# Seven products for every chunk pair of stage 1, norms on four columns, and half of the low parts on GpSimd

### Which function is being tuned?

```python
def _attn_ref(q, k, v, tau):                       # N = 6016 tokens, C = 256
    qn = q / (np.linalg.norm(q, axis=1, keepdims=True) + 1e-06)
    kn = k / (np.linalg.norm(k, axis=1, keepdims=True) + 1e-06)
    s = kn.transpose(0, 2, 1) @ qn / tau            # 256 x 256
    s = s - s.max(-1, keepdims=True)
    a = np.exp(s)
    a /= a.sum(-1, keepdims=True) + 1e-09
    return (v @ a).astype(np.float32)
def _moe_ref(x, w_in, w_out):                       # d_ff = 2048
    h = np.maximum(x @ w_in, 0.0)
    return (h * h @ w_out).astype(np.float32)
def _moe2_ref(x, w_gate, w_val, w_out, rms_g):      # d_ff = 1536
    rms = np.sqrt(np.mean(x * x, axis=-1, keepdims=True) + 1e-06)
    xn = x / rms * rms_g
    g = xn @ w_gate
    silu = g * (1.0 / (1.0 + np.exp(-g)))
    return (silu * (xn @ w_val) @ w_out).astype(np.float32)
```

### Which lines change?

All eight pairs of stage 1's full tiles use seven products. The split operands (`right_hi`, `right_lo`, `right_sum`) get two slots each, one per parity of the pair. ScalarE squares the second chunk of four pairs and VectorE that of the four others (`DVE_SQUARES`). GpSimd makes the low parts of the first two sums (`firsts_low`), VectorE those of the other two. The sum of squares of a tile is copied from one row, written to memory and read back as 128 rows of four columns; root, reciprocal and refinement run on these, and the result goes through memory again to be spread over all partitions. The normalising product moves into the next tile. The combination on GpSimd is done in four instructions in place of six. Stage 2 uses the double slots too.

```diff
+NORM_COLS = 4
+DVE_SQUARES = (1, 3, 4, 5)
+            def spread_norms(t):
+                w = width1(t)
+                n = w // NORM_COLS
+                columns_of_row = norm_row[0:w].rearrange("(p j) -> p j", j=NORM_COLS)
+                sp.wait_ge(row_copied, t + 1)
+                sp.dma_start(sum_row[0:w].unsqueeze(0), rinv[0:1, 0:w]).then_inc(sums_written, 16)
+                sp.wait_ge(sums_written, 16 * (t + 1))
+                sp.dma_start(sum_col[0:n, :], sum_row[0:w].rearrange("(p j) -> p j", j=NORM_COLS)).then_inc(sums_spread, 16)
+                sp.wait_ge(refined, 4 * (t + 1))
+                sp.dma_start(columns_of_row, rinv_col[0:n, :]).then_inc(row_written, 16)
+                sp.wait_ge(row_written, 16 * (t + 1))
+                sp.dma_start(rinv[:, 0:w], norm_row[0:w].partition_broadcast(P)).then_inc(row_loaded, 16)
             def store_x(t):
+                spread_norms(t)
                 sp.wait_ge(x_normalised, DC * (t + 1))
...
+            def firsts_low(t, p):
+                slot = p % 2
+                pool.wait_ge(hidden_hi_done, F1 * t + 2 * p + 2)
+                pool.tensor_tensor(right_lo[:, slot, RAW:RAW + T2, :], right_sum[:, slot, T1:T2, :],
+                                   f32(right_hi[:, slot, RAW:RAW + T2, :]), ALU.subtract).then_inc(firsts_lo_done, 1)
             def tile1(t, buf):                       # GpSimd
                 first = PIECES_AT_ONCE * (t - 1) if known(t, PIECE_TILES + 1) else None
                 if not known(t, 2):
+                    firsts_low(t - 1, PAIRS1 - 1)
+                    normalise(t - 2)
+                firsts_low(t, 0)
+                firsts_low(t, 1)
+                if not known(t, 2):
                     combine1(t - 1)
+                firsts_low(t, 2)
                 rms_sums(t - 1)
+                firsts_low(t, 3)
+                ss_low(t - 1, pair1(t, 3) + 1)
+                if first is not None:
+                    split_piece(first)
+                firsts_low(t, 4)
                 x_low(TILE, t + 1, 1 - buf)
+                firsts_low(t, 5)
                 if first is not None:
-                    for n in range(first, first + PIECES_AT_ONCE):
-                        split_piece(n)
-                normalise(t - 1)
+                    split_piece(first + 1)
+                refine(t - 1)
+                firsts_low(t, 6)
...
+            def seven_pair(t, p, buf):               # ScalarE, every pair
+                s, n, slot, first = F1 * t + 2 * p, pair1(t, p), p % 2, known(t, 2) and p == 0
+                act.wait_ge(pre_ready, s + 1)
+                if first:
+                    act.wait_ge(hidden_done, F1)
+                    act.wait_ge(hidden_hi_done, F1)
+                else:
+                    act.wait_ge(first_squared, n)
+                    act.wait_ge(quarter_squared, n)
+                    act.wait_ge(raw_hi1_done, 2 * n - 1)
+                act.activation(act_out[:, 0, :], bank[2 * p % BANKS][:, :], ACT.Relu).then_inc(act_done, 1)
                 if not first:
+                    act.wait_ge(right_summed1, 4 * n - 2)
                 act.wait_ge(act_done, s + 1)
+                act.activation(right_raw[:, B12, :], act_out[:, 0, HALF_TILE:TILE], ACT.Square).then_inc(quarter_squared, 1)
+                if p == 3:
+                    y_square(t - 1)
                 if p == 4:
                     ss_high(t - 1)
+                act.wait_ge(pre_ready, s + 2)
+                if not first:
+                    act.wait_ge(second_squared, n)
+                    act.wait_ge(raw_hi1_done, 2 * n)
+                act.activation(act_out[:, 1, :], bank[(2 * p + 1) % BANKS][:, :], ACT.Relu).then_inc(act_done, 1)
+                act.wait_ge(act_done, s + 2)
+                if p not in DVE_SQUARES:
+                    act.activation(bank[(2 * p + 1) % BANKS][:, :], act_out[:, 1, :], ACT.Square).then_inc(second_squared, 1)
+                raw_high1(s, n, slot)
+                if p == 1 and known(t, 2):
+                    y_out1()
+                elif p == 1:
+                    m_out1(t - 1)
+                if p == 5:
+                    row_copy(t - 1, bank[1])
+                if p == 6:
+                    root(t - 1)
+                sums_high1(s, n, slot)
+                if p == 1:
+                    x_high(TILE, t + 1, 1 - buf)
...
             def seven_sums1(t, p):                   # VectorE, every pair
...
                 dve.tensor_tensor(total[T1], b12, b11, ALU.subtract).then_inc(right_summed1, 1)
+                if p in DVE_SQUARES:
+                    dve.wait_ge(act_done, s + 2)
+                    dve.scalar_tensor_tensor(out=second[:, :], in0=second[:, :], scalar=0.0, in1=act_out[:, 1, :],
+                                             op0=ALU.max, op1=ALU.mult).then_inc(second_squared, 1)
+                dve.wait_ge(second_squared, n + 1)
+                dve.tensor_tensor(total[T3], b22, b12, ALU.subtract).then_inc(right_summed1, 1)
...
+            def seconds_low1(t, p):
+                slot = p % 2
+                dve.wait_ge(hidden_hi_done, F1 * t + 2 * p + 2)
+                dve.tensor_tensor(right_lo[:, slot, RAW + T2:, :], right_sum[:, slot, T2:, :],
+                                  f32(right_hi[:, slot, RAW + T2:, :]), ALU.subtract).then_inc(hidden_lo_done, 2)
...
             def tile1(t, buf, last=False):           # TensorE
...
                     if p == 3:
-                        pe.wait_ge(raw_lo1_done, 2 * seven1(t, p + 1) + 2)
+                        pe.wait_ge(raw_lo1_done, 2 * (pair1(t, p + 1) + 1))
                         square_sum(t - 1, bank[1])
                     products1(t, p)
```

More of the change, by code:

```diff
@@ L49 @@
 A11, A12, A22, A21 = range(4)
-P1, P7, P2, P3, P4, EIGHTH, P5, P6, X = range(9)
+X, P1, P2, P3, P4, P5, P6, P7 = range(8)
 SLOTS = 4
@@ L73, in build @@
     xnT = nc.dram_tensor("normalised_x", (D, TOKENS), F32, kind="Internal").ap()
+    norm_row = nc.dram_tensor("norm_row", (TILE,), F32, kind="Internal").ap()
+    sum_row = nc.dram_tensor("sum_row", (TILE,), F32, kind="Internal").ap()
     q_blocks = q.rearrange("(p b) c -> p b c", b=BLOCKS)
@@ L104, in build @@
         g_col = sbuf("g_col", [P, DC])
-        sbuf("up_to_a_multiple_of_256_bytes", [P, 16])
+        norm_cols = sbuf("norm_cols", [P, 4, NORM_COLS])
+        sum_col, minus_half_mean, rms, rinv_col = [norm_cols[:, i, :] for i in range(4)]
         ones_r = sbuf("ones_r", [P, P], F32R)
@@ L120, in build @@
             left_raw2 = sbuf("left_raw2", [P, PAIRS2, 2, DC, P], F32, late)
+            m_copy = sbuf("m_copy", [P, 8, HALF_TILE], F32, late)
             left_sum2 = sbuf("left_sum2", [P, PAIRS2, 4, P], F32, late)
-            left_hi2 = sbuf("left_hi2", [P, PAIRS2, 4, P], F32R, late)
-            left_lo2 = sbuf("left_lo2", [P, PAIRS2, 4, P], F32R, late)
+        with ExitStack() as late:
+            sbuf("under_left_raw2", [P, PAIRS2, 2, DC, P], F32, late)
+            y_sq = sbuf("y_sq", [P, DC, TILE], F32, late)
+            rinv = sbuf("rinv", [P, TILE], F32, late)
+            ss_split = sbuf("ss_split", [P, TILE], F32R, late)
         wo1_hi = sbuf("wo1_hi", [P, 4, PAIRS1, P], F32R)
@@ L443, in left_sums1 @@
             def left_sums1():
-                quadrant = [wo1_quadrants[:, :, q, 0:PAIRS1 // 2:2, :] for q in range(4)]
+                quadrant = [wo1_quadrants[:, :, q, :, :] for q in range(4)]
                 total = [left_sum1[:, :, n, :].rearrange("p (h n) d -> p h n d", h=2) for n in range(4)]
@@ L454, in left_sums1, with combine @@
                 pool.tensor_tensor(total[S4], quadrant[A12], total[S2], ALU.subtract).then_inc(left1_summed, 1)
+            def combine(n):
+                m = m_copy
+                pool.tensor_tensor(m[:, P6, :], m[:, P6, :], m[:, P1, :], ALU.add).then_inc(m_folded, 1)
+                pool.wait_ge(m_folded, 2 * n - 1)
+                pool.tensor_tensor(m[:, X:P7 + 1:P7 - X, :], m[:, P5:P7 + 1:P7 - P5, :],
+                                   m[:, P6:P6 + 1, :].to_broadcast([P, 2, HALF_TILE]), ALU.add).then_inc(m_folded, 1)
+                pool.wait_ge(m_folded, 2 * n)
+                pool.tensor_tensor(y_quarters[:, 1:3, :], m[:, X:P7 + 1:P7 - X, :], m[:, P3:P4 + 1, :],
+                                   ALU.add).then_inc(y_combined, 1)
+                pool.tensor_tensor(y_quarters[:, 0:4:3, :], m[:, P1:P7 + 1:P7 - P1, :], m[:, P2:P5 + 1:P5 - P2, :],
+                                   ALU.add).then_inc(y_combined, 1)
@@ L591, in step1 @@
             def step1(f, w):
+                act.wait_ge(pre_ready, f + 1)
                 if f >= 2:
                     act.wait_ge(hidden_done, f - 1)
[L595 to L596 removed]
+                act.activation(act_out[:, f % 2, 0:w], bank[f % BANKS][:, 0:w], ACT.Relu).then_inc(act_done, 1)
+                act.wait_ge(act_done, f + 1)
                 if f >= SLOTS:
                     act.wait_ge(hidden_used, f - SLOTS + 1)
[L599 removed]
```

(130 more changed lines are left out.)

314 lines of the change are left out of this document (141 added, 173 removed).

### What did one profiled run look like?

How to read it: one execution, slowest core, us unless ns; L and a number is a source line. 1 busy time by engine, 2 the same in 40 slices (tenths; PEclk the granted TensorE clock), 3 DMA queues, 4 the chain that set the end, 5 groups by cost and what they waited for, 6 DMA issues and landing times.

```text
span 1142.9 us, 17594 instructions
## 1 busy us (share of the span) xinstructions
PE 1131.7 (99%) x6102; PEld 992.6 (87%) x6102; DVE 797.3 (70%) x1186; ACT 654.1 (57%) x994; POOL 382.4 (33%) x319
## 2 busy tenths in 40 slices
PE   9999999999999999999999899999999999999999
PEld 8898888888888888888887788888888888888898
DVE  6886777777767767767757666767667676776753
ACT  6767777777777777777644444434444443444443
POOL 0110565665545445545653011102111011110120
PEclk9999999999999999999999999999999999999999
DMA  9610101101101101001020101000010000100000
GB/s 369 243 47 1 60 2 65 42 24 66 37 1 38 34 4 37 28 10 38 21 99 1 56 19 38 19 19 18 18 37 18 18 18 18 37 18 14 20 4 30
DMA packets 21273, 48.19 MB, mean 42 GB/s; under 512 B 1888, under 2 KB 3936, under 8 KB 20832
## 3 DMA queue, kind: packets, MB, share of 16 engines
q1 hardware_dynamic: 20640, 46.93, 11.6%
q10 hardware_dynamic: 576, 0.52, 0.1%
HBM read 35.13 MB, written 12.32 MB: 42 GB/s over the span
## 4 chain that ended last, share of the span: by engine, by line
PE 94%; DVE 2%; DMA 2%; POOL 1%; ACT 1%; issue 1%; ACTq 0%; SPq 0%; DVEq 0%
PE bank L1127 18%; PE bank L1128 18%; PE bank L1129 18%; PE y_psum L1274 8%; PE y_psum L1272 8%; PE y_psum L1273 8%; PE y_psum L1300 3%; PE y_psum L1302 3%; PE y_psum L1301 3%; PE bank L1134 2%; DMA qk_raw<-k 1%; PE y_psum L1127 1%; PE y_psum L1129 1%; PE y_psum L1128 1%; DVE sq_sum L826 1%
## 5 line engine op out<-in xcount | busy, mean ns | idle before, releaser
L1103 DVE TENSOR_TENSOR right_raw<-bank,act_out 128x512 f32<-128x512 f32 x120 | 82.7, 690 | 115.8 <-PE bank L1129 110.7
L585 ACT ACTIVATE act_out<-bank 128x512 f32<-128x512 f32 (+1 forms) x192 | 112.5, 586 | 77.9 <-PE bank L1129 72.6
L1012 DVE TENSOR_TENSOR right_lo<-right_sum,right_hi 128x1024 fp32r<-128x1024 f32 x104 | 135.2, 1300 | 30.1 <-ACT right_hi L622 30.1
L402 POOL TENSOR_TENSOR x_lo<-x_raw,x_hi 128x512 fp32r<-128x512 f32 (+1 forms) x48 | 72.2, 1526 | 250.1 <-ACT x_hi L559 248.9
L1127 PE MATMUL bank<-x_hi,w_hi 128*128 128x512 f32 (+1 forms) x384 | 148.3, 386 | 0.1
L1128 PE MATMUL bank<-x_lo,w_hi 128*128 128x512 f32 (+1 forms) x384 | 148.2, 386 | 0.0
L1129 PE MATMUL bank<-x_hi,w_lo 128*128 128x512 f32 (+1 forms) x384 | 147.7, 385 | 0.0
L797 ACT ACTIVATE act_out<-bank 128x512 f32<-128x512 f32 x120 | 71.2, 595 | 110.3 <-PE bank L1129 110.3
L1272 PE MATMUL y_psum<-right_hi,left_hi 128*128 128x256 f32 x416 | 118.2, 284 | 0.0
L1273 PE MATMUL y_psum<-right_lo,left_hi 128*128 128x256 f32 x416 | 118.1, 284 | 0.0
L1274 PE MATMUL y_psum<-right_hi,left_lo 128*128 128x256 f32 x416 | 118.0, 284 | 0.0
(11 more groups left out here) (169 smaller groups left out, 2853.8 us busy)
## 6 DMA issues: line engine op xcount, KB each, us to landing
x_raw<-vT SPq DMA_DIRECT2D x11, 512.0 KB, 4.2
normalised_x<-y SPq DMA_DIRECT2D x11, 512.0 KB, 3.0
x_raw<-normalised_x SPq DMA_DIRECT2D x11, 512.0 KB, 3.7
outT<-y SPq DMA_DIRECT2D x11, 512.0 KB, 2.7
qk_raw<-q SPq DMA_DIRECT2D x9, 512.0 KB, 8.9
qk_raw<-k SPq DMA_DIRECT2D x9, 512.0 KB, 10.4
win_raw<-w_in SPq DMA_DIRECT2D x4, 512.0 KB, 11.5
qk_raw<-w_out SPq DMA_DIRECT2D x2, 1024.0 KB, 12.0
```

The costliest lines, as they stand in the source:

```text
L402: pool.tensor_tensor(x_lo[:, buf, c, 0:w], x_raw[:, c, 0:w], f32(x_hi[:, buf, c, 0:w]), ALU.subtract).then_inc(x_lo_done, 1)
L585: act.activation(act_out[:, f % 2, 0:w], bank[f % BANKS][:, 0:w], ACT.Relu).then_inc(act_done, 1)
L1012: dve.tensor_tensor(right_lo[:, RAW:, :], right_sum[:, :, :], f32(right_hi[:, RAW:, :]), ALU.subtract).then_inc(hidden_lo_done, 2)
L1103: dve.tensor_tensor(raw, halves(bank[2 * k + 1][:, :]), halves(act_out[:, k, :]), ALU.mult).then_inc(hidden_done, 1)
```

### What were the times without the change?

| | |
|---|---|
| median of 3 runs | 1145.4 us (1145.35 to 1147.63) |
| the profiled execution | 1144.74 us, span 1142.9 us |
| TensorE (PE) busy | 1131.7 us, 99% |
| VectorE (DVE) busy | 797.3 us, 70% |
| ScalarE (ACT) busy | 654.1 us, 57% |
| GpSimd (POOL) busy | 382.4 us, 33% |
| granted TensorE clock | 0.999 |

### What was predicted before the run?

TensorE was taken to bound the kernel in stage 1, with ScalarE's lag making it wait: 1145.4 - 9 (matmuls) - 4 (stage 2's entry) + 16 (waits) + 2 (root) = 1150 us, range 1135 to 1162.

### Did it help?

The edit cost 2.4% of the run time.

| | before | after |
|---|---|---|
| median | 1145.86 us | 1173.82 us |
| ratio | 1 | 1.0238, 95% interval 1.0212 to 1.0264 |
| span of the profiled execution | 1142.9 us | 1171.0 us |
| TensorE busy | 1131.7 us, 99% | 1136.0 us, 97% |
| VectorE busy | 797.3 us, 70% | 878.1 us, 75% |

A forecast was written before the change was run, and what follows sets the result against it.

The forecast's parts named there:

- The gain on TensorE: Stage 1, eleven tiles: four of eight pairs go from direct to seven-product, 44 x 0.2 = 9 us less on the path.
- The entry of stage 2: Reciprocals and wide refinements go, four small transfers come, the sum goes out two chunks earlier: 4 of 5.1 us back.
- The root waiting for small transfers behind a 512 KB load: In ScalarE's order the norms' root waits for two chained transfers: up to 1 us per tile, put at 2 us.
- the price of a seven-product pair: On ScalarE 4.6 to 4.7 us start to start, against TensorE's 5.23: only 0.5 us slack per pair, before the tile's extras.
- 1.1 to 1.8 us of wait in every tile: TensorE stands this long per tile in stage 1 because ScalarE's extras delay pair 4's low parts; about 16 us in all.
- The place of the wait: TensorE wants pair 4's low parts 5.2 us after its matmuls, ahead of the square sum, and stands there.
- The way back named in the forecast: Pair 4's lag stays under 2 us, TensorE hardly stands, about 1134 us; faster was given 0.33.

### Why was the prediction right in its way and wrong in its size?

**The gain on TensorE came as forecast.** Four direct pairs per tile, twelve 512-column matmuls 0.227 us apart, turned into 21 matmuls of 256 columns 0.12 us apart, were to bring 9 us. By start-to-start distances about 9.6 us went.

**The entry of stage 2 came out better.** 4 of a 5.1 us wait were to come back. All of it did: with its wait gone and the 1.5 to 2 us that the clock had cost behind it, the run was 7.1 us shorter from the last up projection of stage 1 on (about 0.4 of it matmuls). The reciprocal fell from 1.74 us twice to 0.17 us once.

**The root waiting for small transfers behind a 512 KB load, put at 2 us, did not show.** The trace of the whole run has one wait of ScalarE for such a transfer, of 0.3 us.

**The step that failed is the price of a seven-product pair.** The forecast put its turn on ScalarE and VectorE at 4.6 to 4.7 us, which left 0.5 us of slack against TensorE's 5.23. It had pair 4's low parts end 3.6 us after that pair's second relu, 6.3 us after the pair's matmuls, and TensorE wait 16 us in all. It had no term for what VectorE's low part takes beside GpSimd's. Measured were 5.3 us from pair 4's second relu to pair 5's, above TensorE's 5.23, and 4.2 us from the relu to the end of the low parts; the waits came to 27.6 us at that place. With GpSimd's half started later the same two stretches took 4.6 and 3.5 us, so the forecast's figures held without the collision. Half of the sums' low parts took 1.54 us on average and 1.82 most of the time, because VectorE and GpSimd start their halves at the same moment, both subtracting two tensors in SBUF, and VectorE's stands until GpSimd's 1.30 us are over. Half of the elements so took longer than all of them had in the kernel before (1.35 us).

**This collision is the main cause of the measured outcome.** With GpSimd's half started only after VectorE's, all work being the same, VectorE's took 0.69 us and the kernel 1161.6 us in place of 1173.8: 12 of the 28 us, and half of the 24 us by which the forecast of 1150 was off. With all four low parts back on VectorE, 1024 elements took 1.30 us and the kernel 1161.8 us. With GpSimd's half cut to four columns the kernel took 1154.9 us; the 7 us beyond fit GpSimd's load, whose later combination holds up ScalarE's squares (by up to 1.33 us in the trace of the kernel with the later start), but this is argued from the traces and not shown by a run. The Trainium skill, on the page "SBUF — State Buffer", section "Who interferes with whom", says that a VectorE instruction with two SBUF inputs contends with a GpSimd instruction that reads SBUF, and its rules for kernel authors say that the second to issue blocks until the first finishes; this case's trace agrees (1.82 us beside a 1.30 us instruction, 0.69 alone, and 0.68 for an instruction of that size with one input in PSUM).

**The first five tiles were priced like the others.** The forecast had 1.1 to 1.8 us of wait in every tile. The six later tiles waited 1.58 to 2.32 us, 11.5 in all; the first five waited 2.87 to 3.45 us, 16.0 in all, as much as was forecast for eleven. In the first four VectorE and GpSimd also split stage 2's weights (1.63 us for an instruction of VectorE that took 0.61 with GpSimd's half started later), and in three ScalarE waited for the next tile's input, 4.2 us together. The sum had no term for either. The collision is in these tiles too, and no run takes the parts asunder.

**The place of the wait was named rightly and read wrongly.** The wait was forecast at the square sum, 1.1 to 1.8 us per tile, since this matmul wants pair 4's low parts half a pair early. It was there, 27.6 us in eleven tiles. But the early demand alone was not what cost: with the matmul and both its waits left out (the norms were then computed from one partition's part of the sum) the kernel still took 1168.9 us, and TensorE waited 27 us at the up projections and the tile's turn. Where a wait ends last tells where a lag is paid, not what makes it. Only with the collision out of the way did the place count: then moving the square sum behind the products brought 13.2 us (1161.6 to 1148.4), against 3.9 with the collision.

**A term was missing: the clock.** After seven of the eleven waits, those of 2.27 to 3.45 us, the trace shows a granted clock of 0.50 of full speed, 1.2 in place of 2.4 GHz, for about 3 us, with matmuls of 256 columns 0.21 us apart. Of the 44.5 us by which stage 1's matmuls started later than at full pace, 30.3 are idle time; 10.2 of the other 14 lie in starts 0.06 to 0.2 us late, some 9 us of them at this clock. Predicted were 16 us of waits and none of these. That the kernel would be shorter by that much at full clock is not shown: with the low parts all on VectorE one execution with a mean clock of 0.999 had a span of 1161.1 us and one with 0.994 a span of 1158.6 us.

In sum: -9.6 on the matmuls, -7 at the entry of stage 2, +30.3 of waits, +14 of starts that are late otherwise (some 9 of it at the lower clock), which makes 28. The way back named in the forecast (TensorE hardly stands, 1134 us) was not reached by any run. The best, with the halves apart and the square sum later, took 1148.4 us, ratio 1.0025 (1.0015 to 1.0036) to the kernel before. What keeps it there can be placed, but not shared out among causes. Its matmuls of stage 1 start 17.8 us later than at full pace. Of the ten stretches from one tile's square sum to the next, the first four took 44.4 to 47.1 us; in each of them ScalarE waited 1.4 to 4.4 us for the next input, and stage 2's weights were split. One later stretch took 45.8 us, and in it ScalarE stood 3.48 us without a cause that the profile shows. The five others took 42.3 to 42.6 us, close to the 42.1 that TensorE needs. No run changed the order of the loads or moved the weight splits.

### What carries over to other kernels?

Before work is moved from VectorE to GpSimd, look at what the two will run at the same moment: here two subtractions with all inputs in SBUF that waited for the same semaphore ran one after the other (1.82 us for the one of 0.69), and the half took longer than the whole had. Starting one behind the other, beside instructions of VectorE with an input in PSUM, kept the split without that price. When a chain of engines comes near the pace of the engine it feeds (here 4.6 us against 5.23), count what is left to make up a lag. While the chain was slower than TensorE, moving the place of the wait brought 3.9 us; once it was faster, the same move brought 13.2. Look too for tiles that carry extra work or wait for a load, since the wait per tile is not the same in all. And behind waits of TensorE of some microseconds look at the granted clock: it may have fallen.

### What did the runs show of the hardware?

- A VectorE subtraction of 128x512 with both inputs in SBUF took 0.69 us alone and 1.82 us when it started with a GpSimd subtraction of 1.30 us. GpSimd's was not the slower for it there. In the whole stretch of 350 to 590 us GpSimd's took 1373 ns on average in the changed kernel and 1301 with the start apart. Over the whole changed run VectorE's took under 0.72 us in 15 cases of 88, and GpSimd's 1.7 to 1.8 us in more than ten: now and then GpSimd's is the one that stands.
- The clock: in the changed kernel it fell to 1.2 GHz at the square sum around idle times of 2.27 us and more, and not around those of 1.58 to 2.07 us. The length of a wait doesn't settle it: with all low parts on VectorE only one of five waits of 2.72 to 2.90 us had such a fall with it, and with the square sum behind the products it fell after one of 1.86 us. The Trainium skill, "TensorE: Matmul & The Clock Gate", Part 1, has two levels, 1.2 GHz after idleness and 2.4 GHz when busy; the rows show these two.
- Norms on four columns of 128 rows cost 0.17 us for the reciprocal, 0.28 us each for the two ScalarE steps and 0.2 us for most GpSimd steps. The four transfers of each tile were hidden in stage 1's full tiles but for 7.8 us in which GpSimd waited for the last of them. GpSimd's normalising product comes right after that wait, and behind it in the queue stand the store of the tile and then the load of the next input, for which ScalarE waited 4.2 us in three tiles; what this cost TensorE no run shows.
